# Moving the first expert's weight split into the head loop, and the scatters into one stretch

### What does this kernel compute?

```python
# 1. causal attention with decay: 4 batches x 8 heads, 576 positions, head size 64
scores = q @ k.T / 8 + (cum_i - cum_j)          # cum = cumsum(log(clip(f)))
x = softmax(causal(scores)) @ v                 # -> [2304 tokens, 512]
# 2. mixture of 8 experts, one expert for each token
idx  = argmax(normalised(x) @ normalised(emb).T / tau)
y[t] = gate[t] * (relu(x[t] @ w1[idx]) @ w2[idx])   # w1 512x1024, w2 1024x512
# 3. dense layer
out = softplus(y @ w_in) @ w_out                # 512 -> 2048 -> 512
```

### Which lines change?

It has six parts.

1. PE begins with 24 products of a zeroed bf16 tile into a bank that nothing reads, as soon as DVE has zeroed that tile.
2. q, k and vT (`q1`, `q2`, `k1`, `k2`, `vT_ring`) move from 40 to 64 KB to 136 to 160 KB, the place of raw chunks 1 to 3. The raw weights of expert 0 are loaded to 32 to 64 KB, where their low parts belong, inside the loop: ACT starts the load of two of the four chunks and casts two in each turn, and POOL subtracts in place, in halves of 1024 columns, eight in all.
3. Chunk 0 of expert 1 is loaded from ACT's queue in step 24, the other three in step 32.
4. The ten scatters of the first two batches are issued in one stretch after head 25. DVE makes the low parts of heads 26 and 27. POOL then waits for all ten to land before head 28.
5. SP writes one block of zeros before tile 0 is loaded (before: three), two more behind it, and the load of tile 1 waits for these.
6. In the expert stage `x_meta` moves behind `x_split`, and behind it comes the copy of line 1076 on its own as `y_meta`.

```diff
+        FRAW = at("first_raw", [P, HALF], F32, 32 * KB)
-        q1, q2 = (... 45 * KB + m * 5120 ...)
-        k1, k2 = (... 55 * KB + m * 4608 ...)
-        vT_ring = at("vT_ring", [P, 2, SPAD], F32, 40 * KB)
+        q1, q2 = (... 136 * KB + m * 5120 ...)
+        k1, k2 = (... 146 * KB + m * 4608 ...)
+        vT_ring = at("vT_ring", [P, 2, SPAD], F32, 155 * KB)
...
+        WARM = 24
+        DVE_LOW = (26, 27)
# SP
             for h in range(28, NH):
                 load_head(h, h % 4, h < NH - 2)
-                src, dst = expert_chunk(0, h - 28)
-                sp.dma_start(dst, src).then_inc(raw_loaded[h - 28], 16)
...
-            store_zeros(range(3), zeros_first)
+            store_zeros([0])
...
-            store_zeros(range(3, 6), zeros_rest)
+            store_zeros([1, 2])
             sp.wait_ge(tab_ready, 1)
+            sp.wait_ge(zeros_stored, 16 * 3)
             load_x(1)
-            store_zeros(range(6, E), zeros_rest)
+            store_zeros(range(3, E))
             load_x(2)
# POOL
+            def first_low(c, n, done, cast):
+                low, w = bass.ds(c * CH + (HALF + n * (CH // 2)), CH // 2), bass.ds(c * CH + n * (CH // 2), CH // 2)
+                if n == 0:
+                    pool.wait_ge(wh_done, cast)
+                pool.tensor_tensor(W[:, low], FRAW[:, w], W[:, w].bitcast(F32), ALU.subtract).then_inc(wl_done, 1)
+                pool.wait_ge(wl_done, done)
...
+            with pool.Fori(0, (TAIL - 2) // 8) as i:
+                for u in range(8):
+                    low_qk(i * 8 + (u + 4), u % 2, 0)
+                    if u in (2, 3):
+                        first_low(i, u - 2, i * 4 + (u - 1), i * 2 + 1)
+                    if u in (5, 6):
+                        first_low(i + 2, u - 5, i * 4 + (u - 2), i * 2 + 2)
...
-            SPREAD = {25: range(0, 3), 26: range(3, 6), 27: range(6, 8), 28: range(8, 10)}
...
-            scatter(range(10, WHOLE))
-            low_parts(0, 0, [0])
-            pool.wait_ge(scores_ready, NU * NH)
-            low_parts(0, 0, [1, 2, 3])
+            for h in range(TAIL + 2, DVE_LOW[0]):
+                low_qk(h, h % 2, h // 2)
+            pool.wait_ge(pos_ready, 1)
+            scatter(range(0, 2 * NB))
+            pool.wait_ge(scattered, 16 * 2 * NB)
+            pool.wait_ge(kl_done, DVE_LOW[-1] + 1)
+            for h in range(DVE_LOW[-1] + 1, NH):
+                low_qk(h, h % 2, h // 2)
+            pool.wait_ge(pos_ready, 2)
+            scatter(range(2 * NB, WHOLE))
# ACT, at the end of steps u = 0, 2, 3, 5 of each loop turn i
+                if u == 0:
+                    first_load(i, w1[...], first_raw[0])
+                if u == 2:
+                    first_cast(i, first_raw[0], i * 16 + 16)
+                if u == 3:
+                    first_load(i + 2, w2[...], first_raw[1])
+                if u == 5:
+                    first_cast(i + 2, first_raw[1], i * 16 + 16)
# DVE, in the step of head h, around evac(h - 1, s - 1, 2)
+                if isinstance(h, int) and h + 2 in DVE_LOW:
+                    if h + 2 == DVE_LOW[0]:
+                        dve.wait_ge(kl_done, DVE_LOW[0])
+                    low_q(h + 2)
...
+                if isinstance(h, int) and h + 2 in DVE_LOW:
+                    low_k(h + 2)
# DVE, the tile loop
             with dve.Fori(2, used) as t:
-                x_meta(t + 1)
                 hidden_split(t - 1)
                 relu(t)
                 x_split(t + 1)
+                x_meta(t + 1)
+                y_meta(t - 1)
                 y_copy(t - 1)
# PE
+            pe.wait_ge(warm_set, 1)
+            for _ in range(WARM):
+                pe.matmul(bank(7), warm_sb[:, 0:P], warm_sb[:, :], start=True, stop=True)
```

More of the change, by code:

```diff
@@ L238, in build @@
         sq_done, sq_sum, tau_ready = sem("sq_done"), sem("sq_sum"), sem("tau_ready")
-        zeros_first, zeros_rest = sem("zeros_first"), sem("zeros_rest")
+        zeros_stored, warm_set = sem("zeros_stored"), sem("warm_set")
+        first_raw = [sem(f"first_raw{c}") for c in range(2)]
         raw_loaded = [sem(f"raw_loaded{c}") for c in range(CHUNKS)]
@@ L488, in _ @@
             pool.wait_ge(ppad_set, 2)
-            with pool.Fori(1, (NH - H) // 2) as i:
-                for r in range(2):
-                    low_qk(i * 2 + r, r, i)
+            def first_low(c, n, done, cast):
[4 more added lines that the diff above has]
+                pool.wait_ge(wl_done, done)
+            for h in range(2, 4):
+                low_qk(h, h % 2, 1)
+            with pool.Fori(0, (TAIL - 2) // 8) as i:
[5 more added lines that the diff above has]
+                        first_low(i + 2, u - 5, i * 4 + (u - 2), i * 2 + 2)
             def low_parts(e, par, chunks=range(CHUNKS)):
@@ L627, in act_step @@
                         exps((h - TAIL) // H)
[L628 to L634, removed]
+                    if h == 24:
+                        src, dst = expert_chunk(1, 0)
+                        act.dma_start(dst, src).then_inc(raw_loaded[0], 16)
+                if not isinstance(h, int):
+                    first_weights(batch[0], s - 2)
                 if in_tail(h) and h == NH:
@@ L639, in act_step @@
                         square(x_all[:, WHOLE + i, 0:EARLY], early_sq[:, 0, i:i + 1], WHOLE + i)
-                    for c in (0, 1):
-                        call_chunk(1, c, expert_chunk)
+                    act.wait_ge(scores_ready, NU * NH)
+                    act.wait_ge(kl_done, NH)
+                    act.wait_ge(ve_in, NH // 2)
+                    for c in (1, 2, 3):
+                        src, dst = expert_chunk(1, c)
+                        act.dma_start(dst, src).then_inc(raw_loaded[c], 16)
             def exps(g):
@@ L669, in _ @@
             norms(LAST)
-            for c in (2, 3):
-                call_chunk(1, c, expert_chunk)
             exps(LAST)
@@ L1082, in _ @@
             dve.wait_ge(tab_ready, 1)
+            x_split(0)
             x_meta(0)
-            x_split(0)
-            x_meta(1)
             relu(0)
             x_split(1)
-            x_meta(2)
+            x_meta(1)
             hidden_split(0)
@@ L1091, in _ @@
             x_split(2)
+            x_meta(2)
+            y_meta(0)
             y_copy(0)
             with dve.Fori(2, used) as t:
-                x_meta(t + 1)
                 hidden_split(t - 1)
@@ L1165, in _ @@
             unit(1, 1)
+            y_meta(last)
             y_copy(last)
```

63 lines of the change are left out of this document (42 added, 21 removed).

### What does the profiler show before the change?

The page is one execution under the profiler, slowest core; times in us unless marked ns, Lnnn a source line. Parts: engine busy times, 40 slices in busy tenths (PEclk is TensorE's granted clock), DMA queues, the critical chain, the costliest instruction groups (busy, mean ns, idle before and its releaser), DMA issues.

```text
span 1012.9 us, 17178 instructions
## 1 busy us (share of the span) xinstructions
PE 940.8 (93%) x5512; PEld 823.4 (81%) x5513; DVE 576.9 (57%) x1148; ACT 399.2 (39%) x684; POOL 325.9 (32%) x169
## 2 busy tenths in 40 slices
PE   3999999997944999999999989999999999999997
PEld 2888888886833777887888778989989999899896
DVE  7666667775653577667666755444344444444433
ACT  6555558665632111301222333333333333333332
POOL 7334333344666153643777541010010000100101
PEclk9999999999976999999999999999999999999999
DMA  6544454544757344552565510000010010000000
GB/s 150 121 113 101 112 119 117 119 130 150 225 191 222 113 150 141 190 183 83 194 220 207 186 53 21 11 32 21 11 42 21 12 40 10 31 0 0 32 1 31
DMA packets 56009, 98.95 MB, mean 98 GB/s; under 512 B 23648, under 2 KB 23648, under 8 KB 55456
## 3 DMA queue, kind: packets, MB, share of 16 engines
q1 hardware_dynamic: 39040, 51.18, 18.7%
q10 hardware_dynamic: 14016, 37.76, 11.3%
q0 software_dynamic: 2912, 9.46, 2.6%
HBM read 81.14 MB, written 17.22 MB: 97 GB/s over the span
## 4 chain that ended last, share of the span: by engine, by line
PE 86%; DVE 5%; issue 4%; POOL 2%; DMA 2%; SPq 0%; ACT 0%; POOLq 0%; DVEq 0%; ACTq 0%
PE ps L1408 19%; PE ps L1421 19%; PE ps L1343 11%; PE ps L1364 11%; PE ps L1236 9%; PE ps L1197 6%; PE ps L1220 5%; PE ps L1352 2%; PE ps L1253 2%; POOL xs_dram L503 1%; DMA x_raw<-xs_dram 1%; PE ps L1198 1%; PE ps L1327 1%; PE ps L1395 1%; DMA xs_dram<-x_all,pos 1%
## 5 line engine op out<-in xcount | busy, mean ns | idle before, releaser
L497 POOL TENSOR_TENSOR W<-raw,W 128x2048 fp32r<-128x2048 f32 x40 | 183.1, 4603 | 141.2 <-ACT W L684 141.2
L1421 PE MATMUL ps<-W,ghl 128*128 128x512 f32 x864 | 215.5, 394 | 1.3 <-DVE ghl L1129 1.3
L1408 PE MATMUL ps<-yTh,W 128*128 128x384 f32 x768 | 198.9, 340 | 2.0 <-DVE yTl L1117 2.0
L1421 PEld LDWEIGHTS ps<-W,ghl 128*128 128x128 f32 x864 | 160.6, 188 | 31.9 <-DVE ghl L1129 1.6
L1123 DVE SCALAR_TENSOR_TENSOR sp_a<-ps,sp_a 128x384 f32<-128x384 f32 x96 | 53.5, 557 | 210.2 <-ACT sp_a L713 210.2
L684 ACT CAST W<-raw 128x2048 fp32r<-128x2048 f32 x36 | 67.1, 1909 | 222.0 <-PE ps L1343 84.8
L709 ACT ACTIVATE sp_a<-ps 128x384 f32<-128x384 f32 x96 | 47.3, 492 | 259.3 <-PE ps L1408 255.5
L1408 PEld LDWEIGHTS ps<-yTh,W 128*128 128x128 f32 x768 | 141.1, 190 | 9.1 <-issue 2.2
L535 POOL DMA_INDIRECT out<-out_sb,out_row x18 | 17.3, 960 | 380.9 <-DVE out_sb L1142 379.1
L1408 PE MATMUL ps<-yTl,W 128*128 128x384 f32 x384 | 130.3, 339 | 0.0
L1236 PE MATMUL ps<-v_ring,pT_sb 128*128 128x100 f32 (+1 forms) x960 | 120.7, 268 | 2.0 <-DVE lgh L811 1.9
(11 more groups left out here) (227 smaller groups left out, 1272.0 us busy)
## 6 DMA issues: line engine op xcount, KB each, us to landing
raw<-w ACTq DMA_DIRECT2D x28, 1024.0 KB, 5.7
qk_raw<-qkT SPq DMA_DIRECT2D x64, 288.0 KB
x_raw<-xs_dram SPq DMA_DIRECT2D x22, 257.0 KB, 4.7
ys_dram<-y_sb SPq DMA_DIRECT2D x21, 256.5 KB, 5.3
y_raw<-ys_dram SPq DMA_DIRECT2D x18, 256.5 KB, 2.6
vT_ring<-vT SPq DMA_DIRECT2D x16, 288.0 KB, 4.4
v_ring<-v SPq DMA_DIRECT2D x32, 128.0 KB, 4.0
raw<-w SPq DMA_DIRECT2D x4, 1024.0 KB, 7.5
```

The costliest lines, as they stand in the source:

```text
L497: pool.tensor_tensor(wcols(par, 1, c), RAW[c][:, :], wcols(par, 0, c).bitcast(F32), ALU.subtract).then_inc(wl_done, 1)
L1408: ins = pe.matmul(bank(f_ % 2, GN), W[:, a:a + P], y[par][:, c, :], start=(m == 0), stop=(m == 3 * DC - 1))
L1421: ins = pe.matmul(bank(2 + k), ghl[:, (f_ + 2) % 4, part, k * P:k * P + P], W[:, a:a + DM], start=(f_ == 0 and m == 0), stop=(f_ == FC2 - ...
```

### What were the times without the change?

| | us |
|---|---|
| median of 3 runs (lowest, highest) | 1010.86 (1009.87, 1014.97) |
| the profiled execution | 1014.71 |
| its span, first to last instruction | 1012.9 |
| of it: PE busy | 940.8 (93%) |
| DVE busy | 576.9 (57%) |
| ACT busy | 399.2 (39%) |
| POOL busy | 325.9 (32%) |
| mean granted clock of TensorE | 0.978 of full |

### Did it help?

The edit saved 0.75% of the run time.

The changed kernel took 1005.76 us in the median of 5 runs (1002.75 to 1006.97); the kernel before took 1014.13 us in the median of 5 on the same chip. The ratio is 0.9925, 95% interval 0.9905 to 0.9944: faster by 0.56 to 0.95%. The forecast was 1005.8 us, so the value was met, but partly by luck. The forecast gain was 5.05 us from a median of 1010.86; the measured one is 8.4 us from a median that came out higher with more runs (1012.2 to 1013.9 in the four later jobs). The profiled executions say the same as the medians: 1014.71 to 1005.88 us, spans 1012.9 to 1004.0.

A forecast was written before the change was run, and what follows sets the result against it. PE, busy 93% of the span, was taken as the bound, leaving only its stalls and lower-clock time. Terms -11.0 - 3.4 + 0.25 + 1.4 + 3.2 + 4.5 = -5.05 us from 1010.86 gave 1005.8 us, range 991 to 1010.

The forecast's parts named there:

- Part 4: Heads 26 to 31: the ten scatters in one stretch remove PE's whole 11.6 us stall, less 0.6 for DVE: -11.0 us.
- the first scatter starts at 210.79 as before: Scatter stretch on POOL: first start unchanged, tenth at 223.0, head 28 ready at 233.0, 2.8 us to spare.
- The 0.6 us set aside for DVE: Heads 26 and 27: cost kept for DVE's four subtractions beside transposes and third-batch routing; bounds 0 and 3.0 us.
- The landing: Last scatter before the tiles: lands in 3.0 us instead of 6.42 with emptier DMA engines: -3.4 us, bounds -3.4 and 0.
- Parts 5 and 6 ahead of the loop: Before the tile loop: tile 1's meta copy is held, delaying tile 2's load and w2 of tile 0: +1.4 us.
- Part 6 in the loop: Tile loop and exit: y_meta held by POOL's next chunk, +3.2 us over the tiles and +4.5 us at the exit.
- POOL gets in between: Tile loop: POOL's next chunk starts between the back-to-back x_meta and y_meta, as between two DVE casts at 218.28.
- The rival that named the slip: Tile loop: y_meta slips in ahead of POOL's chunk, three tiles gain 1.4 us each; 993.9 us, chance 0.30.
- Part 1: Kernel start: zeroing the tile adds 0.25 us to DVE's chain; the 24 products gain nothing, bounds 0 and -4.
- the rival in which the clock is still up at head 0: Head 0's mask product takes 0.23 us, not 0.33; worth up to 4 us, about 1003 us; chance 0.15.
- Parts 2 and 3 in the loop: Head loop: ACT casts and POOL subtractions for the first expert fit idle gaps, cost nothing; upper bound 7.6 us.
- The base: Starting time: median of 1010.86 us for the kernel before, from which the forecast gain was taken.

The follow-up runs named there:

- experiments 5 and 6: Kernel before with POOL's loop over the heads ended at head 20, not 24: with ten scatters in one stretch 1001.44 us; with scatters spread 1011.44 us.
- experiment 3: Kernel before with only the ten scatters in one stretch and DVE making the low parts of heads 26 and 27: 1005.45 us, ratio 0.9935.
- experiment 10: Changed kernel with reductions for the meta copies, no first products, and the third batch's routing spread over one more step: 992.87 us, ratio 0.9789.
- experiment 8: Changed kernel with expert 1's first megabyte loaded behind the heads again and three blocks of zeros ahead of tile 0: 1006.45 us, ratio 0.9928.
- experiments 4 and 7: Changed kernel: 4 with scatters spread again and all low parts on POOL, 1011.24 us; 7 without the first products and their zeroing, 1003.49 us.
- Experiment 2: Changed kernel with the two 128 x 2 meta copies made as reductions over one element: 991.91 us, ratio 0.9820.
- the other two pairs: Kernels differing by the reductions alone: changed kernel without first products, 1003.49 to 994.44 us; kernel before with scatter stretch and loop ended at head 20, 1001.44 to 992.49.

### Why was the prediction right in its value, and where it failed?

The likeliest outcome was forecast at a gain of 5.05 us, and the profiled span lost 8.9. Point by point:

- **Part 4** (-11.0; -9.8). The mechanism was right: the spare time at head 28 was 7.0 us (forecast 2.8), and DVE's work held no scatter. The forecast let the first scatter stay where it was; experiments 5 and 6 show that the loop's end, which part 2 moved by the way, had held it back by 3.8 us (4.97 of idle time for 1.21; 4.3 in experiment 3's kernel). Without that, part 4 gives 7.7 us (experiment 3). So the step that failed is "the first scatter starts at 210.79 as before", and it failed in the safe direction. The 0.6 us set aside for DVE was too little: 1.9 us stay, of which experiment 10 finds 1.2 in the routing of the third batch.
- **The landing** (-3.4; -3.8) was right, and experiment 8 shows its cause, in two pieces undone together.
- **Parts 5 and 6 ahead of the loop** (+1.4; +2.3) was right in each step, the held copy of tile 1 included. That hold was not certain: in the profiles of experiments 4 and 7 the copy took 0.26 us, the forecast's lower bound, and w2 of tile 0 came 29.6 and 29.4 us after the last scatter's start instead of 31.6. The failed step here is that w2's length was taken as unchanged, without a look at the clock: PE stood 5.20 us ahead of the transposes at 324.48, and w2 behind it took 2.2 us more.
- **Part 6 in the loop** (+7.7; -0.1) was wrong, and it is the largest miss of the sum. The failed step is "POOL gets in between", taken from two casts of some 0.5 us. Two copies of 0.16 us came out otherwise. In the four profiles with the changed kernel's order a held `x_meta` stands right ahead of `y_meta` 56 times, and in 55 the second slipped in. The one other shows the forecast's mechanism; timeline of DVE in the kernel of experiment 4:

```profile
423.02 2.70 DVE L1131 COPY tile_meta<-x_raw 128x2 f32 x1
425.64 4.65 DVE L1138 COPY y_sb<-tile_meta 128x2 f32 x1
```

  The race exists, with odds I had the wrong way round.
- **The rival that named the slip** was right there and wrong in its time, 993.9. It gave the loop 4.2 us for the gaps of three tiles. It didn't ask what is late once y_meta isn't: the load of x, behind the held x_meta. Experiment 2, where neither is held, got 6.7 us with the exit, and the other two pairs 5.9 and 6.0.
- **Part 1** (+0.25) was right that nothing is gained; the rival in which the clock is still up at head 0 came true in its sign (0.23 us) and not in its 4 us, since head 2 waits for its load.
- **Parts 2 and 3 in the loop** cost nothing, as forecast: PE's pace in the heads is 8.52 and 7.40 us, as before.
- **The base.** The forecast was set on a median of three runs that lay 1.4 to 3.1 us under the medians of 11 to 17 runs in the four later jobs. Set on those, the same sum gives 1007.2 to 1008.9, and on the 1014.13 of the changed kernel's own job 1009.1, 3.3 us too much. That 1005.8 was met to 0.1 us is luck: a base 3.3 us too low hid a gain forecast 3.3 us too small, and within the sum 3.9 us of errors one way stood against 7.8 the other way.

The Trainium skill (SBUF — State Buffer, "SBUF: two separate sides") gives the shared port pair to whichever starts first of a GpSimd operation and a DVE operation in a two-port mode, as a plain SBUF copy, or one with two SBUF inputs, the latter only against a GpSimd operation that reads SBUF. The runs agree in these cases: the 128 x 2 copy held for 4.1 us, the reduction in its place 0.15, DVE's passes from PSUM at their 0.69 us, the subtraction of 128 x 40 held for 4.12 beside POOL's subtraction and that of 64 x 576 at its 0.76 beside scatters. The prediction had given the rule without these conditions and had set it against part 4. By them it speaks for part 4, and for the copies an operation of neither kind was the largest gain in this case. The casts of q beside the scatters (209.38 and 209.87, 0.46 and 0.45 us, in the changed kernel) have their normal length too, and the scatters around them their pace: no run here shows DVE holding back a scatter.

### What carries over to other kernels?

When an instruction of a few values takes microseconds beside another engine's long one, don't reorder it: a reorder moves the hold to the next thing in line (here from the output copy to the load of x, for 0 us); change the instruction so that it isn't held (9 to 14 us in the medians). For every wait that a change takes away, write down what is late next, and look whether a wait is caused by something that the change moves by the way, such as the end of a loop. Test each part of a bundle alone: three small edits gave here what six parts and more gave together.

### What was not expected of the hardware?

- The first indirect transfer of POOL started 5.52 us (4.97 before) after POOL's last work, for nothing that the profile names, when the hardware loop had ended two heads earlier, and 1.21 us when it had ended six heads earlier (experiments 3, 5, 6). What POOL does in those 3.8 to 4.3 us stays open; the profile names no releaser.
- Behind a held copy of DVE a second one of 0.16 us, back to back, passes ahead of POOL's next instruction in 55 of 56 cases.
- The granted clock between 24 and 31 us differs from execution to execution of nearly the same work (1.00, 0.76, 0.51 to 0.59), and with it the time by 3 us; a median of three can be off by that. PE had gaps of 1.2 to 3.2 us before it in all of them.
